# Reordering of the first group: highs and lows before a weight split and the gate scans, spreads before the first scores

**Trace summary.** One profiled execution on the slowest core, in us unless ns is written; L12 is line 12 of the kernel. 1 busy time (PEld: TensorE's weight loads), 2 busy tenths in 40 slices (PEclk: granted clock), 3 DMA queues, 4 the chain that ended last, 5 costly groups with the idle time before them and its releaser, 6 DMA issues.

```text
span 412.5 us, 10076 instructions
## 1 busy us (share of the span) xinstructions
PE 406.8 (99%) x3883; PEld 385.9 (94%) x3883; DVE 259.5 (63%) x534; ACT 278.0 (67%) x481; POOL 163.0 (40%) x130
## 2 busy tenths in 40 slices
PE   8998999999999999999999999999999999999997
PEld 5798999999999999999999999999989988998896
DVE  6687877695687759536366667866564465455460
ACT  5987557246426624622475798979779778887991
POOL 4478605223330422332078046550452254155243
PEclk9999999999999999999999999999999999999999
DMA  6994710440170049000422400000000000010001
GB/s 210 291 306 134 166 50 3 114 154 0 52 188 25 1 112 289 15 3 2 143 75 66 119 10 2 2 32 2 0 33 1 2 0 0 2 64 2 1 2 64
DMA packets 15827, 28.21 MB, mean 68 GB/s; under 512 B 2544, under 2 KB 8432, under 8 KB 15792
## 3 DMA queue, kind: packets, MB, share of 16 engines
q1 hardware_dynamic: 15404, 26.74, 21.9%
q10 hardware_dynamic: 388, 0.99, 0.7%
HBM read 25.73 MB, written 2.00 MB: 67 GB/s over the span
## 4 chain that ended last, share of the span: by engine, by line
PE 86%; ACT 6%; issue 3%; DVE 2%; POOL 1%; DMA 1%; ACTq 0%; DVEq 0%; POOLq 0%
PE bank L1240 41%; PE bank L1248 27%; PE bank L1493 10%; PE bank L1168 2%; PE bank L1183 2%; PE bank L1199 1%; ACT decay L546 1%; POOL act_lo L507 1%; PE bank L1209 1%; DMA qs<-q_t 1%; PE bank L1215 1%; PE bank L1469 1%; ACT soft L710 1%; ACT act_hi L725 0%; DVE top L807 0%
## 5 line engine op out<-in xcount | busy, mean ns | idle before, releaser
L507 POOL TENSOR_TENSOR act_lo<-hid,act_hi 128x512 fp32r<-128x512 f32 x48 | 66.0, 1407 | 96.4 <-ACT act_hi L725 96.4
L1240 PE MATMUL bank<-x_lo,wi_hi 128*128 128x256 f32 x330 | 88.6, 283 | 0.0
L1248 PE MATMUL bank<-wo_hi,act_hi 128*128 128x320 f32 x256 | 79.6, 311 | 1.0 <-DVE act_lo L231 1.0
L1248 PE MATMUL bank<-wo_hi,act_lo 128*128 128x320 f32 x256 | 79.1, 309 | 0.0
L1248 PE MATMUL bank<-wo_lo,act_hi 128*128 128x320 f32 x256 | 79.1, 309 | 0.0
L231 POOL TENSOR_TENSOR act_lo<-act,act_hi 128x512 fp32r<-128x512 f32 x28 | 36.2, 1293 | 102.7 <-ACT act_hi L573 102.7
L1240 PE MATMUL bank<-x_hi,wi_hi 128*128 128x256 f32 x220 | 64.5, 293 | 0.0
L1240 PEld LDWEIGHTS bank<-x_lo,wi_hi 128*128 128x128 f32 x330 | 63.1, 191 | 0.0
L1240 PE MATMUL bank<-x_hi,wi_lo 128*128 128x256 f32 x220 | 62.2, 283 | 0.0
L918 DVE TENSOR_TENSOR act<-bank,act 128x512 f32<-128x512 f32 x48 | 33.1, 690 | 44.0 <-ACT act L567 43.4
L567 ACT ACTIVATE act<-bank 128x512 f32<-128x512 f32 x48 | 28.7, 597 | 41.4 <-PE bank L1240 39.1
(11 more groups left out here) (154 smaller groups left out, 934.1 us busy)
## 6 DMA issues: line engine op xcount, KB each, us to landing
stage<-w_out SPq DMA_DIRECT2D x8, 640.0 KB, 4.6
decay<-neg_top_rows SPq DMA_DIRECT2D x8, 512.0 KB, 3.7
stage<-w_in SPq DMA_DIRECT2D x6, 512.0 KB, 6.9
ks<-k_t SPq DMA_DIRECT2D x12, 160.0 KB
kt<-k_tok SPq DMA_DIRECT2D x6, 320.0 KB, 6.9
out<-out_sb SPq DMA_DIRECT2D x12, 160.0 KB, 1.9
v<-v_tok SPq DMA_DIRECT2D x5, 328.0 KB, 6.3
qs<-q_t SPq DMA_DIRECT2D x10, 160.0 KB
```

The lines of the kernel that those rows point to most:

```text
L507: pool.tensor_tensor(act2_lo[:, half, p, :], hid[:, p, :], act2_hi[:, half, p, :], ALU.subtract).then_inc(low2, 1)
L1240: last = pe.matmul(dst, w, x, start=(n == 0), stop=(n == len(parts) - 1))
L1248: last = pe.matmul(dst[b][:, 0:DM], a[:, t], w[:, j, :], start=(first and n == 0), stop=(last_tile and n == 2))
```

**Starting point.**

| what | value |
|---|---|
| median of three timed runs | 415.46 us (414.88, 421.29, 415.46) |
| the profiled execution's own time, and its span | 414.31 us, 412.5 us |
| granted TensorE clock | 1.00 in all 40 slices |
| TensorE busy | 406.8 us, 99% of the span |
| VectorE, ScalarE, GpSimd busy | 259.5, 278.0, 163.0 us |
| TensorE share of the chain that ended last | 86% |
| TensorE busy in 0 to 22.3 us of the span | 20.98 us |
| TensorE busy in 33.10 to 34.17 us | 0.02 us |
| TensorE busy in 34.17 to 56.0 us | 21.83 us |
| gate scan of chunk 2 on VectorE | from 27.08 to 31.63 us |

**Task.**

```python
for t in range(S):                                   # attention, D = 40
    m_new = max(f[t] + m, i[t])
    f_stab, i_stab = exp(f[t] + m - m_new), exp(i[t] - m_new);  m = m_new
    C = f_stab * C + i_stab * outer(v[t], k[t])
    n = f_stab * n + i_stab * k[t]
    y[t] = sigmoid(o[t]) * (C @ q[t]) / max(abs(n @ q[t]), 1)
x = reshape(y, (1536, 320))
h = x @ w_in1;  x = (h - tanh(h)) @ w_out1           # 320 -> 2048 -> 320
h = x @ w_in2;  out = (h * tanh(softplus(h))) @ w_out2
```

**Patch.** On ScalarE in group 0, the highs of tile pairs 1 and 2 come before the split of weight unit 4; in the front, a weight row block of heads 8 to 11 is exponentiated before that of heads 0 to 3, and each high of x comes before the half split of weight unit 0. On VectorE, the gate scan of chunk 2 moves behind the low of pair 3, the lows of pairs 1 and 2 move up ahead of two weighings of scores, and the split of the second top row moves behind the first two mixes. On TensorE, heads 8 to 11 are spread before the first scores, one mask moves behind those scores, and one filler product is left out.

```diff
--- before.py
+++ after.py
@@ -598,9 +598,9 @@
             tanh(0, 1)
             tanh(0, 2)
             split_high(act_, 3)
-            split_high(act_, 4)
             high_part(0, 1)
             high_part(0, 2)
+            split_high(act_, 4)
             output_gate(1)
             tanh(0, 3)
             split_high(act_, 5)
@@ -661,15 +661,15 @@
         act_.dma_start(v1[:, :, :], v_tok[bass.ds(0, 1)].rearrange("a t h d -> (a t) h d")).then_inc(v_in, 16)
         act_.dma_start(og[:, :, :], o_tok[bass.ds(0, 1)].rearrange("a t h d -> (a t) h d")).then_inc(og_in, 16)
         weights_from_rows(0, 1)
+        weights_from_rows(0, 2)
         weights_of(0, 0)
-        weights_from_rows(0, 2)
         weights_from_rows(0, 3)
         gate_exponentials(1, 1)
         output_gate(0, NB)
         act_.wait_ge(c_dve, 1)
         for b in range(NB):
+            x_high(y_turned, acc, b, b + 1, y_high)
             split_high(act_, 0, b)
-            x_high(y_turned, acc, b, b + 1, y_high)
         weights_from_rows(1, 1)
         split_high(act_, 1)
         split_high(act_, 2)
@@ -844,9 +844,9 @@
                                                 ALU.add, ALU.min)
             last.then_inc(exponents, 1 if turned is None else 2 * NQ)
 
-        def weigh_scores(c, q, banks=score):
-
-            dve.wait_ge(weights, NQ * c + q // 2 * 2 + 2)
+        def weigh_scores(c, q, banks=score, needs=None):
+
+            dve.wait_ge(weights, NQ * c + q // 2 * 2 + 2 if needs is None else needs)
             dve.wait_ge(scores, 2 * c + q // 2 + 1)
             d = decay[:, HB * (q // 2) + q % 2:HB * (q // 2 + 1):2, :]
             dve.tensor_tensor(d, banks[q % 2][:, :].rearrange("p (h t) -> p h t", h=QH), d,
@@ -951,16 +951,16 @@
         scan_sums(1, 1, 1)
         exponents_of(0, 0, spread_banks[0][0])
         scan_maxima(1, 1)
-        weigh_scores(0, 0)
-        weigh_scores(0, 1)
+        weigh_scores(0, 0, score, 3)
+        weigh_scores(0, 1, score, 3)
         dve.wait_ge(a_turned, 2)
-        split_top(1)
         gate_columns(0, True)
         weigh_scores(0, 2, acc)
         weigh_scores(0, 3, acc)
         dve.tensor_copy(cols[:, 0:NH], inter[:, 2 * P:2 * P + NH]).then_inc(a_cols, 1)
         for b in range(NB):
             mix(0, b, True)
+        split_top(1)
         for b in range(NB):
             x_low(acc, b, y_high, b + 1, x_ready)
         for b in range(NB):
@@ -976,15 +976,15 @@
             weigh_scores(1, 1)
             low_part(dve, 0, 0)
             residue(0, 1)
-            scan_gates(2, 0)
             residue(0, 2)
+            low_part(dve, 0, 1)
+            low_part(dve, 0, 2)
             weigh_scores(1, 2)
             weigh_scores(1, 3)
-            low_part(dve, 0, 1)
             mix(1, 0, False)
-            low_part(dve, 0, 2)
             residue(0, 3)
             low_part(dve, 0, 3)
+            scan_gates(2, 0)
             residue(0, 4)
             mix(1, 1, False)
             low_part(dve, 0, 4)
@@ -1408,8 +1408,8 @@
         pe.wait_ge(filler_ready, 1)
         keep_dense(6)
         pe.wait_ge(c_pool, 4)
-        for q in range(1, NQ):
-            mask_rows(0, q)
+        mask_rows(0, 1)
+        mask_rows(0, 2)
         turn_first_column(0, inter[:, 0:NH])
         keep_dense(1)
         pe.wait_ge(top_split, 1)
@@ -1417,9 +1417,10 @@
         spread_rows(0, 1)
         keep_dense(1)
         spread_rows(0, 0)
+        spread_rows(0, 2)
         scores_of(0, 0, 0, True)
         scores_of(0, 0, 1, True)
-        spread_rows(0, 2)
+        mask_rows(0, 3)
         spread_rows(0, 3)
         pe.wait_ge(a_cols, 1)
         turn_gates(0, True)
@@ -1427,7 +1428,6 @@
         keep_dense(1)
         scores_of(0, 1, 0, True, acc)
         scores_of(0, 1, 1, True, acc)
-        keep_dense(1)
         for part in range(2):
             sum_chunk(0, 0, part, True)
         keep_dense(2)
```

**After the run.** Slower: a run takes 0.94% more time than it did.

The changed kernel took 418.83 us (median of four, 418.68 to 419.01) against 415.17 us for the kernel before on the same chip: ratio 1.0094, with a 95% interval of 1.0074 to 1.0114. The profiled execution shows a span of 417.0 us, 4.5 us more than before. TensorE was busy for 408.5 us instead of 406.8 us: the loss is mostly time in which TensorE did nothing, and some in which it did the same work more slowly.

A forecast was written before the change was run, and what follows sets the result against it. TensorE was taken to bound the kernel (busy 99% of the span, 86% of the chain of waits), so only its idle time could be won. Minus 1.05 plus 0.5 minus 0.1, about minus 0.6 us, gave 414.8 us, range 413.2 to 416.8.

The forecast's parts named there:

- The hole: TensorE in group 0, before the second outward pair: earlier highs and lows close its 1.05 us wait, minus 1.05 us.
- What the start gives back: Front: ScalarE work up to pair 0's tanh about 0.8 us later, first outward pair waits about 0.5 us, plus 0.5.
- The front itself: Start of the kernel, before group 0's first inward products: the reordering gives about 0.1 us, minus 0.1.
- The late scan: VectorE, gate scan of chunk 2: costs little if its rows and the next loads come in time; no term in the sum.
- The prediction's own way to a slower kernel: Scan ends near 41 instead of 31.6 us; rows and chunk 2 loads late, TensorE waits for mix, rows, queries; about 417 us.

**Why the prediction was wrong.**

**What it said.** It expected 414.8 us, 0.6 us less: a gain at TensorE's one hole in group 0, a smaller loss at the start; and it held that the gate scan of chunk 2, moved late on VectorE, costs little. The time was 418.83 us, 0.94% slower than before and above the range.

**The hole.** Right. TensorE's wait of 1.05 us for the low of pair 1 is gone. That low ended at 31.05 us, as forecast (near 31), 2.7 us ahead of its outward pair at 33.74; the low of pair 2 ended at 33.01 and is used at 37.42. The two took 3.59 us beside GpSimd's weight split, where one takes 0.69 us undisturbed. With the scan put back and the lows left early the hole stayed closed too (6.68 us between the first two outward pairs, 7.88 before), in a profile whose front ran 6 us late; so the gain may not have needed the late scan at all, which stays open.

**What the start gives back.** The mechanism was right, the size too small. The forecast was that the half split of weight unit 0, now in front of ScalarE's further work, delays the low of pair 0 by about 0.8 us and the first outward pair by 0.5. ScalarE's tanh of pair 0 came 0.79 us later (22.51 against 21.72), the low ended 0.78 us later (26.92 against 26.14), near the 26.9 of the forecast, and the first outward pair came 0.78 us later. There was no slack to take up a part of it: in both kernels that pair begins 0.15 us after the low ends (26.29 and 27.07). TensorE also waited 0.56 us for the queries of chunk 1, but behind the late low this cost nothing more. That wait stands in three profiles with the changed front (0.56, 0.23 and 3.28 us) and in neither of the two with the old front; whether the new order causes it, no run shows. The front itself gave nothing (+0.05 us at the first inward products, 0.1 us of gain forecast). At the fourth outward pair TensorE was 0.50 us ahead, close to the forecast of 0.6.

**The late scan: the step that failed.** The prediction said it "costs little if its rows and the next loads still come in time". In its sum that is a term of nothing. It looked at what reads the scan and, in its sum, not at what stands behind the scan in VectorE's order. The residue of pair 4 and the second mix of chunk 1 (VectorE's weighing and adding up of the attention sums) stand there, and TensorE's turn of the next gate rows, a transpose, waits for that mix. Before, the mix ended at 44.58 us, 1.2 us ahead of TensorE's turn at 45.80. Now a scan of 5.8 us stood right ahead of it; it ended at 48.55 us, and TensorE waited 3.23 us. This is the main cause of the measured outcome: with the scan alone moved in the kernel before, the ratio was 1.0103 (1.0073 to 1.0134), as large as for the whole change within the intervals, and TensorE's way from the first outward pair to group 1 was 3.1 us longer, of the 3.7 us of the whole change; with the scan put back and the rest of the change kept, the wait for the mix was gone and most of the loss with it (half of the ten times between 415.09 and 416.17 us; ratio over nine of the ten 1.0059, 1.0015 to 1.0103). What the five shorter times leave over, some 0.9 us, belongs to the rest of the change or to the scatter; no run separates these. The prediction's own way to a slower kernel named a wait for the mix, but among late rows and loads, with a scan that ends near 41 us and a time of 417 us. The scan ended at 45.0 us. Its rows were complete at 45.93 us, half a microsecond after TensorE was ready for them at 45.46; the mix alone held TensorE for the other 2.6 us.

**Why 3 us and not a few tenths.** The scan was moved beside GpSimd's splits of weight units 5 and 6 (37.2 to 44.5 us). When GpSimd wrote zeros for unit 6 instead of reading it, the scan took 2.84 us instead of 5.8 and the wait shrank to 0.27 us: 3 us of scan time and 3 us of wait are the same 3 us. Unit 5 was still split beside the scan's first instruction, which took 1.70 us; with GpSimd idle, in the front, it takes 0.40. The six instructions of a whole scan took 1.65 us in the front (2.84 to 4.49). So neither the order nor the company does it alone: the order takes up the slack of 1.2 us, and the company adds the 3 us. Even without unit 6, the order left TensorE waiting 0.68 us for the low of pair 7, which came 0.9 us later than before; that kernel took 415.2 us and gained nothing. The Trainium skill, "SBUF — State Buffer", section "Who interferes with whom", says that a VectorE instruction with two inputs in SBUF, the on-chip memory, contends with a GpSimd instruction that reads SBUF and not with one that only writes. The Trainium skill, "SBUF — State Buffer", section "Summary: rules for kernel authors", adds that the second of the two to issue is blocked until the first finishes. The trace agrees: 1.74 and 1.96 us beside the reads, 0.28 and 0.47 us beside a memset, and ends that follow the ends of GpSimd's instructions.

**What the wait is tied to.** TensorE's turn overwrites a bank that only the first instruction of the mix reads, and that one ended at 46.08 us; the program lets the turn wait for the mix's last instruction, at 48.55. Released by the first, and with the rows complete at 45.93, the turn could have begun near 46.2 instead of 48.69 us: about 2.5 us earlier, an estimate from these rows that no run tests.

**A wait costs more than its length.** Behind the idle 3.23 us TensorE was granted half its clock for about 3.4 us, and the work up to the turn of y, the transpose of the attention's result, took 6.36 us against 4.73. With the wait filled by useless products the clock stayed at 1.00 and the same work took 4.84 us. What that would give back is less: with the faster matmuls the low of pair 7 was no longer in time, TensorE waited 0.70 us for it, and its way from the first outward pair to group 1 was only 0.4 us shorter than in the changed kernel. That kernel as a whole took 422.06 us where 417.3 had been expected, and its profiled execution waited 3.28 us for a load in the front, so the total says nothing here. The Trainium skill, "TensorE: Matmul & The Clock Gate", section "What's actually happening", describes a clock gate that is set by how busy TensorE has recently been. By that rule the filled wait keeps the clock, and the trace agrees. The ledger of the span is then: half a microsecond gained by 43.5 us, 3.4 us lost at the turn of the gate rows, 1.6 us lost to the clock, nothing after it: 4.5 us in all, the difference of the two spans.

**What to carry to other kernels.**

When work is moved later on an in-order engine, sum up what stands behind its new place, not only what reads its result: who waits for the next five instructions, and how much slack they had in the old trace (here 1.2 us, against a scan of 1.65 us in the front and 5.8 us in its new place). Look at what GpSimd does at the new place and price VectorE's work by its duration in that company: the same scan took 4.6 us in its old place, 5.8 in the new one, and 2.8 there once GpSimd wrote zeros for unit 6 instead of reading it. Look also at which instruction a wait is tied to: here it was the last of the mix, 2.5 us behind the last read of the bank in question. And a wait of TensorE can cost more than its length: here 3.2 us of it went with a loss of nearly 5 by the turn of y.

**What the runs showed that I had not expected.**

A VectorE instruction that is lengthened beside GpSimd ends shortly after a GpSimd instruction does, whatever its own size. L805 handles 16 x 128 elements and takes 0.28 us beside the memset and 1.74 us behind a GpSimd instruction of 1.9 us. L809 handles 16 x 1, and in the kernel before it took 1.34 us in the scan of chunk 2 against 0.15 in the changed kernel; it ended at 31.49 us, GpSimd's instruction at 31.48. L852, which reads one of its inputs from a bank of TensorE's results, keeps 0.68 us beside the same splits, against 0.67 us in the front. Measured by their own length, short instructions therefore lose most there: two of them, 0.28 and 0.47 us long beside the memset, cost the scan 3 us.

The half clock isn't certain after such a wait: with the scan alone moved, the wait of the profiled execution was 2.68 us and the clock fell to 0.50, while one of its ten executions kept a mean of 1.000 and was 0.9 us faster than the next (417.55 against 418.47 us). That one wasn't profiled, so how long its wait was isn't known.
